# ScalarE's order in an attention pair: the 512-key exponential ahead of block 6's rounding

**Profile.** How to read it: one execution, slowest core, us unless ns; L and a number is a source line. 1 busy time by engine, 2 the same in 40 slices (tenths; PEclk the granted TensorE clock), 3 DMA queues, 4 the chain that set the end, 5 groups by cost and what they waited for, 6 DMA issues and landing times. The chain is left out here.

```text
span 1013.3 us, 15146 instructions
## 1 busy us (share of the span) xinstructions
PE 995.2 (98%) x5742; PEld 922.8 (91%) x5742; DVE 670.0 (66%) x1065; ACT 468.8 (46%) x967; POOL 262.1 (26%) x256
## 2 busy tenths in 40 slices
PE   8999999988999999999999999999999999999998
PEld 7999999977999999999999998989889989989987
DVE  7888888887887744446544457788776455664453
ACT  6999999953443432214232125544443223332232
POOL 3677687684441000000000042234100100000000
PEclk9999999999999999999999999999999999999999
DMA  6445555446878585555555443667776455465532
GB/s 147 118 119 146 155 140 129 121 152 242 299 283 305 213 314 224 223 191 193 209 227 192 187 177 135 245 224 255 262 290 250 170 185 215 158 249 186 188 125 103
DMA packets 95863, 201.33 MB, mean 199 GB/s; under 512 B 62128, under 2 KB 72368, under 8 KB 82864
## 3 DMA queue, kind: packets, MB, share of 16 engines
q1 hardware_dynamic: 94736, 200.11, 56.7%
q10 hardware_dynamic: 1056, 0.26, 0.1%
HBM read 139.46 MB, written 56.17 MB: 193 GB/s over the span
## 5 line engine op out<-in xcount | busy, mean ns | idle before, releaser
L1038 PE MATMUL ps_h<-xs_hi,Wh 128*128 128x384 f32 x1680 | 431.7, 338 | 6.2 <-DVE kept L1506 2.0
L1038 PEld LDWEIGHTS ps_h<-xs_hi,Wh 128*128 128x128 f32 x1680 | 303.1, 188 | 30.7 <-issue 2.8
L1084 PE MATMUL ps_y<-Wo,u_hi 128*128 128x512 f32 x576 | 179.1, 392 | 0.0
L1038 PE MATMUL ps_h<-xs_lo_t,Wh 128*128 128x384 f32 x480 | 161.5, 336 | 0.0
L1065 PE MATMUL ps_y<-u_hi,Wo 128*128 128x512 f32 (+1 forms) x576 | 144.5, 337 | 3.3 <-DVE u_lo L1734 3.3
L1309 ACT ACTIVATE X<-X 128x768 f32<-128x768 f32 x84 | 70.8, 843 | 149.6 <-DVE X L1521 115.7
L1281 ACT ACTIVATE kept<-ps_h 128x384 f32<-128x384 f32 x60 | 29.1, 485 | 206.9 <-PE ps_h L1038 206.9
L1038 PE MATMUL ps_h<-xs_lo_b,Wh 128*128 128x384 f32 x360 | 120.8, 335 | 0.0
L1084 PEld LDWEIGHTS ps_y<-Wo,u_hi 128*128 128x128 f32 x576 | 105.8, 188 | 12.0
L1084 PE MATMUL ps_y<-Wo,u_lo 128*128 128x512 f32 x288 | 114.2, 397 | 0.0
L1065 PEld LDWEIGHTS ps_y<-u_hi,Wo 128*128 128x128 f32 x576 | 101.6, 189 | 10.5 <-issue 3.6
(11 more groups left out here) (100 smaller groups left out, 1671.5 us busy)
## 6 DMA issues: line engine op xcount, KB each, us to landing
Wh<-wh_kept SPq DMA_DIRECT2D x40, 1792.0 KB, 7.3
wh_kept<-Wh SPq DMA_DIRECT2D x19, 1792.0 KB, 8.5
Wo<-wo_kept SPq DMA_DIRECT2D x28, 1024.0 KB, 5.8
wo_kept<-Wo SPq DMA_DIRECT2D x14, 1024.0 KB, 6.5
raw<-in_moe_w_out SPq DMA_DIRECT2D x14, 512.0 KB, 4.2
o_sum<-o_both SPq DMA_DIRECT2D x32, 144.0 KB, 2.4
rcp_cols<-rcp_rows SPq DMA_DIRECT2D x32, 144.0 KB, 3.3
k_nat<-in_k SPq DMA_DIRECT2D x32, 128.0 KB, 2.6
```

The source lines that it names most:

```text
L1038: last = pe.matmul(bank(m, b), slot[:, part, w, kt, :], moving, start=first and kt == 0 and j == 0, stop=kt == 1 and j == 2, skip_group_ch ...
L1084: last = pe.matmul(ps_y[:, t * BANK:(t + 1) * BANK], u[r % 2][:, f, toks], slot[:, part, f, :], start=first_in_chunk(r) and f == 1 and j == 0,
```

**Timings so far.**

| | us |
|---|---|
| median of 3 runs (1014.7 to 1016.37) | 1015.62 |
| the profiled execution's own time | 1015.13 |
| its span in the profile | 1013.3 |
| TensorE busy | 995.2 (98%) |
| VectorE busy | 670.0 (66%) |
| ScalarE busy | 468.8 (46%) |

**Task.**

```python
scores = scale * np.matmul(q, k.transpose(0, 1, 3, 2))     # (4, 8, 576, 576)
scores = np.where(block_i >= block_j, scores, -1000000000.0)  # blocks of 64
scores = scores - np.max(scores, axis=-1, keepdims=True)
attn = np.exp(scores)
attn = attn / (np.sum(attn, axis=-1, keepdims=True) + 1e-09)
return np.matmul(attn, v).astype(np.float32)
...
x = _moe_ref(x=x, **moe_kwargs)
return _moe2_ref(x=x, **moe2_kwargs)
```

**Modification.** ScalarE's exponential of block 7 moves from the head of the next period to the end of its own, ahead of the rounding of group 4 (block 6): the two change places. The table that counts the exponentials follows; the sequence of exponentials among themselves is as before.

```diff
-        P_ORDER = ((7, -1), (0, 0), (1, 0), (4, 0), (3, 0), (2, 0), (6, 0), (5, 0), (8, 0))
+        P_ORDER = ((0, 0), (1, 0), (4, 0), (3, 0), (2, 0), (6, 0), (5, 0), (8, 0), (7, 0))
...
             def period(n):
-                exps(n - 1, 7)
                 probs_to_hi(n - 1, 2)
...
                 probs_to_hi(n, 0)
                 outputs_late_out(n - 1, 0)
                 probs_to_hi(n, 3)
+                exps(n, 7)
                 probs_to_hi(n, 4)
```

**Predicted.** TensorE, almost without a gap in the attention stage, was taken as the bound: stops of 0.55 us instead of 0.23 us, 15 x 0.32 = 4.8 us, gave 1020.4 us, range 1016.8 to 1023.2.

**Effect.** Run time went up by 0.56%.

The changed kernel takes 1020.83 us (median of 6 runs, 1019.7 to 1022.95) against 1015.85 us of the kernel before in 6 runs: a ratio of 1.0056, 95% interval 1.0044 to 1.0069. It is slower by 4.98 us, inside the range, 0.4 us above the forecast.

What follows compares the result with a forecast made beforehand.

Steps and rivals of the forecast that it cites:

- The removed wait: TensorE's wait for ScalarE's 512-key exponential, once per pair in the attention stage, was to go: 0.23 us.
- The delay on VectorE: VectorE's subtraction of block 6 was to run 0.65 us late, with three maxima and block 4's subtraction behind it.
- The bank that binds: TensorE was to stop some 0.55 us for block 7's transposes, whose bank block 4's late subtraction empties.
- ScalarE's own stop: ScalarE's next-pair exponentials, at 104.52 us before, were to wait for maxima ending near 105.2 us, beside TensorE's wait.
- The count: About 15 places of 16 pairs in the attention stage, 0.32 us more each, 4.8 us in all.
- The way to faster: VectorE catches up before the bank is needed; only the removed wait counts, some 3.5 us: 1012.1 us, chance 0.07.

**Why the prediction was right.**

The forecast was slower by 4.8 us, 1020.4 us, and 1020.83 us was measured, 4.98 us above the kernel before.

**The main cause.** ScalarE's rounding of block 6's transposed probabilities comes one 512-key exponential later. VectorE, which subtracts the rounded part from them and whose order is fixed, waits 0.60 us for it and hands the delay on to the maxima of the next pair's scores and to block 4's subtraction. These subtractions empty the banks of `ps_w` that TensorE fills next, so TensorE stops for 0.47 us ahead of block 8's transposes and 0.12 us ahead of block 7's. With the slower start behind a stop these cost 0.68 us per pair, and the stop that the change removed had cost 0.30 us. A steady pair went from 11.91 to 12.29 us, 0.38 us more. With the exponential earlier than before (by 0.28 us) but the rounding not late (a copy of outputs put behind both instead), a pair took 11.63 us and the kernel 1014.95 us, 0.9996 of the kernel before: the price is the rounding's delay, not the exponential's new place. No run moved the copy alone, so it may have a share in these 11.63 us.

**The removed wait.** It was said that TensorE's wait per pair for the exponential, 0.23 us in the rows of its weight loads, would go. It went: none of these waits is left. It was worth a little more than its row, 0.30 us with the slower product behind it. With TensorE's and VectorE's queues rearranged in the same way in both kernels, the moved exponential made a pair 0.20 us shorter (11.90 against 12.10 us; 1016.96 against 1019.26 us for the kernels), so the gain is real and was only outweighed.

**The delay on VectorE.** The forecast was that block 6's subtraction would come 0.65 us late and take the maxima and block 4's subtraction with it. VectorE's stop is 0.60 us. The Trainium skill, "PSUM — Partial Sum Buffer", section "Engine vs sequencer instructions", calls VectorE's queue a strict FIFO; the trace agrees, block 4's subtraction starts at 107.52 us although its rounding ended at 106.60 us.

**The bank that binds.** The forecast named the bank of block 7's transposes, with a stop of some 0.55 us. The sum is nearly right (0.59 us), the place only in part: four fifths of the stop come earlier, ahead of block 8's transposes, for which block 6's own subtraction has to be over. The forecast's own times say as much: that subtraction was to end near 104.8 us, and without the wait for the exponential block 8's transposes, at 104.71 us before, would have been due near 104.48 us. The name matters less than it seems. With an output product put ahead of block 8's transposes on TensorE, that stop went and the other grew to 0.67 us: a pair stayed at 12.29 us and the kernel at 1021.11 us. The latest work in VectorE's queue fixes the sum, as forecast.

**ScalarE's own stop.** It was said that ScalarE's wait for the maxima, 0.71 us per pair in the trace, lies beside TensorE's and adds nothing. With the two maxima put ahead of the late subtraction it was gone, and a pair went only to 12.14 us, the kernel to 1018.94 us; the 0.15 us are TensorE's stop of 0.12 us ahead of block 7's transposes, which block 4's earlier subtraction takes away, and 0.03 us of slower start behind it. The larger wait was the smaller cause.

**The count.** 15 places of 0.32 us were counted, 4.8 us in all. That 4.98 us came so close is partly luck. A steady pair cost 0.38 us, since both terms were too small: 0.55 us against 0.68 us for the stops that came, 0.23 us against 0.30 us for the one that went. Two pairs in the middle of the attention stage gave some of it back: before, they were already 0.35 and 0.63 us over 11.91 us (12.26 and 12.54 us), with VectorE waiting for GpSimd's denominators, and in the longer pair these waits are gone. And the last pair grew by 1.0 us, more than the others, which was not foreseen.

**The way to faster** had 1012.1 us with a chance of 0.07. It needs VectorE to have caught up, which it didn't. Even with the rounding on time it isn't reached: a steady pair then takes 11.63 us, but the kernel 1014.95 us, since VectorE's waits for GpSimd's denominators rise from 2.6 to 5.8 us over the stage, 2.28 us of them in a single pair of 13.55 us. That these waits take the gain is read from the trace of that run; no run with lighter GpSimd work was made.

**What to carry to other kernels.**

When two instructions on a nearly full engine change places, price the one that is passed, and follow it through the next engine's fixed order to the buffer it releases: here 0.66 us of delay came out as 0.59 us of TensorE's stops. Price a stop up to where the next work starts, not by its gap alone: with the slower start behind them these stops cost 0.68 us. Take the sum of the stops in one period as the price, since one stop alone may only move when work is shuffled around it. A wait listed as longer (0.71 us on ScalarE) can cost next to nothing, and a wait that is taken away pays in full only until the next resource sets the pace.

**What the runs showed of the hardware.**

A stop of TensorE cost more here than its gap. The 320-column product held up for 0.19 us took 0.25 us to the start of the next one, where 0.15 us is taken without a stop.

The last pair's extra microsecond seems to come from VectorE and GpSimd. There VectorE splits weights, a subtraction of 1024 columns per partition with both inputs in SBUF, and GpSimd adds two halves of the outputs. In the kernel before the two start together; in the changed kernel GpSimd's addition starts first. The timeline of GpSimd and of VectorE in the changed kernel:

```profile
204.04 3.77 POOL L848 TENSOR_TENSOR o_sum<-o_both,o_sum 64x576 f32<-64x576 f32 x2 [0.43 <-DMA o_sum<-o_both]
```

```profile
204.44 2.11 DVE L1541 TENSOR_TENSOR Wh<-w_sum,Wh 128x1024 fp32r<-128x1024 f32 x1
206.47 0.54 DVE L1492 TENSOR_TENSOR pt_lo<-ps_w,pt_hi 128x384 fp32r<-128x384 f32 x1
```

and the same two in the kernel before, in the timeline of 199 to 202 us:

```profile
200.19 2.50 POOL L848 TENSOR_TENSOR o_sum<-o_both,o_sum 64x576 f32<-64x576 f32 x1
200.19 1.21 DVE L1541 TENSOR_TENSOR Wh<-w_sum,Wh 128x1024 fp32r<-128x1024 f32 x1
```

The same subtraction takes 1.21 us when it starts with GpSimd's and 2.11 us when it starts 0.40 us behind it; the median of the 19 such subtractions is 1.215 us in either trace. One such addition takes 1.41 us elsewhere. In the kernel before it took 2.50 us, about 1.1 us more. In the changed kernel the first of the two, if it took its 1.41 us, was over near 205.45 us, and the subtraction ended 1.1 us later: it looks as if the one that starts later stands still until the other is done. Block 4's subtraction behind it started at 206.47 us, and TensorE stopped for 1.04 us ahead of the last pair's block 7, the longest such stop of the stage. The Trainium skill, "SBUF — State Buffer", section "Who interferes with whom", says that a VectorE instruction with two SBUF inputs contends with a GpSimd instruction that reads SBUF, and that the order of issue decides which one blocks; these rows agree. No run here took this contention away by itself.
